# Attention and feed-forward layers in one program block, the first mish inside attention's last steps

## What was changed

Attention and feed-forward become functions that return one program for each engine, and one block runs them one behind the other, so that the engines no longer meet in between. The buffers of both layers now live at the same time, so those of the second are placed over dead ones of the first, and waits keep them apart: the slice loads wait for the last scores to be read, the gate load for the last values, and the first four slices have semaphores of their own. Table load, mish and low part of tile 0, and the rounding of slice 4 are called from inside attention's programs (`meanwhile`); slice 5 is rounded between the mish of tiles 1 and 2. The memset of `ones` goes from GpSimd to the start of VectorE's program.

The core of the diff, without changes of indentation:

```diff
+    shared.heads_at = nc.sbuf_base
         q_st = sb("q_st", [P, 4, S], F32R)
         k_hi = sb("k_hi", [P, 4, S], F32R)
         q_mask = sb("q_mask", [P, 4, S], F32R)
         k_mask = sb("k_mask", [P, 4, S], F32R)
+    shared.prob_at = nc.sbuf_base
+    prob = sb("prob", [P, 4, S])
...
+    shared.turned_at = nc.sbuf_base
+    p_turned = sb("p_turned", [P, 2, 2, QT, HS])
...
-        block = ctx.enter_context(nc.Block())
-
-        @block.sync
-        def _(sp):
+    def sync(sp):
...
             for u in range(4):
-                sp.dma_start(w_raw[:, u, :], slices[u, :, :]).then_inc(shared.slice_loaded[u], 16)
+            sp.dma_start(w_raw[:, u, :], slices[u, :, :]).then_inc(first_slices[u], 16)
+        sp.wait_ge(items_used, score_item(STEPS - 1) + 1)
...
                 if part == 2:
-                    last.then_inc(out_ready, 1)
+                last.then_inc(out_ready if c < CHUNKS - 1 else shared.values_done, 1)
...
             values(CHUNKS - 1, 2)
             reciprocals(CHUNKS - 1)
             pe.wait_ge(shared.slice_lo, 2)
             hidden_tile(pe, shared, shared.hid[1], 1, 0)
+        pe.wait_ge(shared.slice_lo, 3)
+        hidden_tile(pe, shared, shared.aux[0], 2, 0)
+        pe.wait_ge(normed, CHUNKS)
+        pe.wait_ge(x_lo_ready, PAIRS + 1)
...
+    def vector(dve, meanwhile):
...
+        dve.memset(shared.ones[:, :], 1.0).then_inc(shared.ones_ready, 1)
...
             invert(CHUNKS - 1)
             normalise(CHUNKS - 2)
+        meanwhile()
             normalise(CHUNKS - 1)
...
+    def scalar(act, meanwhile):
...
                 move_left(n)
                 if n + 2 < STEPS:
                     exponentials(n + 2)
+            if n + 3 == STEPS:
+                act.preload_act_table_set("mish")
...
             for n in range(STEPS):
                 step(n)
+        meanwhile()
             move_recips(CHUNKS - 1)
...
-        staged = sb("staged", [P, 4, 2 * NC])
-        w_hi_late = sb("w_hi_late", [P, 4, 2 * NC], F32R)
-        w_lo_late = sb("w_lo_late", [P, 4, 2 * NC], F32R)
+    staged = at("staged", [P, 4, 2 * NC], shared.heads_at)
+    w_hi_late = at("w_hi_late", [P, 4, 2 * NC], shared.heads_at + 32 * NC, F32R)
+    w_lo_late = at("w_lo_late", [P, 4, 2 * NC], shared.heads_at + 64 * NC, F32R)
...
-        g_hi = sb("g_hi", [P, 4, NC], F32R)
-        g_lo = sb("g_lo", [P, 4, NC], F32R)
-        out_sb = sb("out_sb", [P, TT, NC])
+    g_hi = at("g_hi", [P, 4, NC], shared.prob_at, F32R)
+    g_lo = at("g_lo", [P, 4, NC], shared.prob_at + 16 * NC, F32R)
+    out_sb = at("out_sb", [P, TT, NC], shared.turned_at)
...
             for u in range(4, 8):
                 load(u, u, static)
+        sp.wait_ge(shared.values_done, 1)
             sp.dma_start(gate_raw[:, :, :], w_gate).then_inc(gate_loaded, 16)
...
-            pe.wait_ge(slice_lo, 3)
-            hidden_tile(pe, shared, tile2_ps, 2, 0)
-
...
+    def first_scalar(act):
+        mish_high(act, 0, static_tile, hid[0])
+        slice_high(act, 4, static, None)
+
+    def scalar(act):
...
-            act.preload_act_table_set("mish")
-            mish_high(0, static_tile, hid[0])
-            slice_high(4, static, None)
-            mish_high(1, static_tile, hid[1])
-            mish_high(2, static_tile, tile2_ps)
-            for u in range(5, 8):
-                slice_high(u, static, None)
+        mish_high(act, 1, static_tile, hid[1])
+        slice_high(act, 5, static, None)
+        mish_high(act, 2, static_tile, tile2_ps)
+        for u in range(6, 8):
+            slice_high(act, u, static, None)
...
+    def first_vector(dve):
+        mish_low(dve, 0, static_tile, hid[0])
...
-                for k in range(M1):
+            for k in range(1 if first else 0, M1):
...
 def build(nc, q_t, k_t, v_p, proj_rows, mask_consts, slices, w_gate, out):
     with ExitStack() as ctx:
         shared = Shared(nc, ctx)
-        attention(nc, shared, q_t, k_t, v_p, proj_rows, mask_consts, slices)
-        feed_forward(nc, shared, slices, w_gate, out)
+        heads = attention(nc, ctx, shared, q_t, k_t, v_p, proj_rows, mask_consts, slices)
+        layers = feed_forward(nc, ctx, shared, slices, w_gate, out)
+        block = ctx.enter_context(nc.Block())
...
+        @block.scalar
+        def _(act):
+            heads.scalar(act, lambda: layers.first_scalar(act))
+            layers.scalar(act)
```

More of the change, by code:

```diff
@@ L10 @@
+from collections import namedtuple
 from contextlib import ExitStack
@@ L39, in round_high, with attention @@
     return pool.tensor_tensor(out, in_, one.to_broadcast(shape), ALU.mult)
-def attention(nc, shared, q_t, k_t, v_p, proj_rows, mask_consts, slices):
+def attention(nc, ctx, shared, q_t, k_t, v_p, proj_rows, mask_consts, slices):
     BH, _, S = q_t.shape
@@ new lines, in attention @@
+    pq_lo = sb("pq_lo", [P, 2, P], F32R)
+    pk_st = sb("pk_st", [P, 2, P], F32R)
+    consts = sb("mask_rows", [P, 6])
+    one = sb("one", [P, 1])
+    neg_max = sb("neg_max", [P, 4])
+    row_sum = sb("row_sum", [P, 2, 3, 2])
+    sum_eps = sb("sum_eps", [P, 6])
+    inv_sum = sb("inv_sum", [P, 6])
+    inv_wide = sb("inv_wide", [P, 3, 2, D])
+    inv_sb = sb("inv_sb", [P, HS])
+    o_norm = sb("o_norm", [P, S])
+    heads_loaded = [sem("heads_loaded0"), sem("heads_loaded1")]
+    v_loaded = [sem("v_loaded0"), sem("v_loaded1")]
@@ new lines, in attention @@
+    consts_loaded = sem("consts_loaded")
+    first_loaded = [sem(f"first_loaded{i}") for i in range(4)]
+    proj_ready = sem("proj_ready")
+    head_parts = sem("head_parts")
+    q_copied = [sem(f"q_copied{i}") for i in range(4)]
+    first_highs = sem("first_highs")
+    first_lows = sem("first_lows")
+    items_ready = sem("items_ready")
+    items_used = sem("items_used")
+    q_masked = sem("q_masked")
+    k_masked = sem("k_masked")
+    exps_ready = sem("exps_ready")
+    turns_ready = sem("turns_ready")
@@ new lines, in attention, with place @@
+    left_moved = sem("left_moved")
+    right_moved = sem("right_moved")
+    out_ready = sem("out_ready")
+    eps_added = sem("eps_added")
+    inv_ready = sem("inv_ready")
+    inv_spread = sem("inv_spread")
+    recips_ready = sem("recips_ready")
+    recips_moved = sem("recips_moved")
+    normed = sem("normed")
+    x_hi_ready = sem("x_hi_ready")
+    x_lo_ready = sem("x_lo_ready")
+    slice_highs = sem("slice_highs")
+    first_slices = [sem(f"first_slices{i}") for i in range(4)]
+    def place(n):
+        pair, s = divmod(n, PS)
+        return pair, s // 2, s % 2
@@ new lines, in tensor, with scores, bits, turn @@
+    def tensor(pe):
+        def scores(m):
+            pair, t, side = place(m)
+            slot, item = (2 * pair + side) % 4, score_item(m)
+            if t == 0:
+                h = 2 * pair + side
+                pe.wait_ge(head_parts, 4 * h + 4)
+                if h >= 2:
+                    pe.wait_ge(q_copied[h % 4], 16 * ((h - 2) // 4 + 1))
+                pe.wait_ge(q_masked, h + 1)
+                pe.wait_ge(k_masked, h + 1)
+            pe.wait_ge(items_used, item - 1)
+            q_cols = slice(t * P, (t + 1) * P)
+            for c in range(2):
+                k_cols = slice(c * HS, (c + 1) * HS)
+                dst = score_ps[item % 2][:, c, 0:HS]
+                pe.matmul(dst, q_st[:, slot, q_cols], k_hi[:, slot, k_cols], start=True, stop=False)
+                last = pe.matmul(dst, q_mask[:, slot, q_cols], k_mask[:, slot, k_cols], start=False, stop=True)
+            last.then_inc(items_ready, 1)
+        def bits(pair, side):
+            item = bits_item(pair, side)
+            if pair == 0:
+                pe.wait_ge(first_lows, 2 + 2 * side)
+            else:
+                pe.wait_ge(head_parts, 4 * (2 * pair + 1) + 4)
+            if item >= 2:
+                pe.wait_ge(items_used, item - 1)
+            for c in range(2):
+                cols = slice(c * HS, (c + 1) * HS)
+                parts = []
+                for j in range(2):
+                    slot = (2 * pair + j) % 4
+                    if side == 0:
+                        parts += [(pq_hi[:, j, :], q_st[:, slot, cols]), (pq_lo[:, j, :], q_st[:, slot, cols])]
+                    else:
+                        parts += [(pk_st[:, j, :], k_hi[:, slot, cols]), (pk_st[0:D, j, :], k_mask[0:D, slot, cols])]
+                for i, (w, x) in enumerate(parts):
+                    last = pe.matmul(score_ps[item % 2][:, c, 0:HS], w, x, start=(i == 0), stop=(i == 3))
+            last.then_inc(items_ready, 1)
+        def turn(n):
+            pe.wait_ge(exps_ready, n + 1)
+            for half, moved in ((0, left_moved), (1, right_moved)):
+                if n >= 1:
+                    pe.wait_ge(moved, n)
+                for kt in range(3):
+                    cols = slice((3 * half + kt) * P, (3 * half + kt + 1) * P)
+                    last = pe.transpose(turn_ps[half][:, kt * P:(kt + 1) * P], prob[:, n % 4, cols],
+                                        ident[:, :])
```

(221 more changed lines are left out.)

1276 lines of the change are left out of this document (497 added, 779 removed).

## The program it belongs to

```python
# attention: B=2, H=8, S=768, D=64; keys count only where the 6 hash bits agree
scores = np.where(mask, scale * np.matmul(q, k.transpose(0, 1, 3, 2)), -1000000000.0)
attn = np.exp(scores - np.max(scores, axis=-1, keepdims=True))
attn = attn / (np.sum(attn, axis=-1, keepdims=True) + 1e-09)
x = np.matmul(attn, v)                     # then laid out as 1536 tokens x 512

# feed-forward: 512 -> 2048 -> 512
h = x @ w_in
g = h * np.tanh(np.log1p(np.exp(h)))       # mish
x = g @ w_out

# experts: 8 of 512 -> 1024 -> 512, weighted by a doubly normalised gate P
for e in range(E):
    out += P[:, e:e + 1] * (np.maximum(x @ w1[e], 0.0) @ w2[e])
```

## Where the time went without the edit

| what | value |
|---|---|
| median of 3 runs (lowest, highest) | 1606.31 us (1605.83, 1609.23) |
| profiled execution: its own time / span | 1606.63 us / 1604.8 us |
| busy in the span: TensorE / weight load / VectorE / ScalarE / GpSimd | 99% / 80% / 29% / 29% / 24% |
| instructions, loads in DMA packets | 17875, 26400 packets, 81.89 MB |
| waits of TensorE from its list of waits: in attention's steps | 6.1 us in 7 (for p_turned), 3.7 us in 2 (for k_mask) |
| the same: at the start / at the seam | 2.7 us (pk_st) / 3.5 us (g_lo) |
| granted TensorE clock, 284 to 288 us / 296 to 300 us | 1.00 / 0.97 |
| attention's last transposes (L291), start and length | 272.37 us, 0.88 us |
| attention's last values (L306) and reciprocals (L319), start | 275.92 us, 279.94 us |
| ScalarE's first rounding of a slice behind the seam (L818), start | 287.41 us, after 0.98 us idle for the load |

### One profiled run, no edit

The page is one execution under the profiler, slowest core; times in us unless marked ns, Lnnn a source line. Parts: engine busy times, 40 slices in busy tenths (PEclk is TensorE's granted clock), DMA queues, the critical chain, the costliest instruction groups (busy, mean ns, idle before and its releaser), DMA issues.

```text
span 1604.8 us, 17875 instructions
## 1 busy us (share of the span) xinstructions
PE 1582.7 (99%) x7409; PEld 1279.9 (80%) x7409; DVE 461.4 (29%) x812; ACT 459.2 (29%) x750; POOL 386.7 (24%) x193
## 2 busy tenths in 40 slices
PE   8999999999999999999999999999999999999999
PEld 6776667788888878888888888888888888888887
DVE  6777775111111223221121211211112112112121
ACT  5666655544444411211121121121121112112110
POOL 4454353444444400210120040031021012004000
PEclk8999999999999999999999999999999999999999
DMA  4222220432322300110120020020011002001000
GB/s 151 65 84 80 69 73 1 158 99 92 105 92 94 104 0 1 54 52 0 32 74 0 12 94 0 1 79 27 1 53 53 0 28 77 0 7 47 27 27 27
DMA packets 26400, 81.89 MB, mean 51 GB/s; under 512 B 3152, under 2 KB 5328, under 8 KB 26320
## 3 DMA queue, kind: packets, MB, share of 16 engines
q1 hardware_dynamic: 26320, 80.76, 15.4%
HBM read 74.85 MB, written 3.15 MB: 49 GB/s over the span
## 4 chain that ended last, share of the span: by engine, by line
PE 81%; DVE 0%; ACT 0%; DMA 0%; issue 0%; DVEq 0%
PE wide_ps L543 13%; PE wide_ps L545 13%; PE wide_ps L544 13%; PE ps L768 11%; PE ps L770 11%; PE ps L769 11%; PE ps L697 3%; PE ps L698 3%; PE ps L699 3%; DMA staged<-slices 0%; DVE out_sb L970 0%; PE wide_ps L734 0%; PE wide_ps L733 0%; PE wide_ps L756 0%; ACT L886 0%; ACT w_hi_late L818 0%
## 5 line engine op out<-in xcount | busy, mean ns | idle before, releaser
L846 ACT ACTIVATE g_hi<-wide_ps 128x512 fp32r<-128x512 f32 x192 | 114.8, 598 | 870.8 <-PE wide_ps L545 870.8
L943 DVE SCALAR_TENSOR_TENSOR g_lo<-wide_ps,g_hi 128x512 fp32r<-128x512 f32 x192 | 132.8, 692 | 778.5 <-ACT g_hi L846 778.5
L656 POOL TENSOR_TENSOR w_lo_early<-staged,w_hi_early 128x1024 fp32r<-128x1024 f32 x52 | 124.4, 2392 | 773.7 <-ACT w_hi_early L818 773.7
L543 PE MATMUL wide_ps<-x_hi,w_hi_early 128*128 128x512 f32 x480 | 188.3, 392 | 3.9 <-DVE g_lo L921 3.5
L545 PE MATMUL wide_ps<-x_hi,w_lo_early 128*128 128x512 f32 x480 | 187.7, 391 | 0.0
L544 PE MATMUL wide_ps<-x_lo,w_hi_early 128*128 128x512 f32 x480 | 187.7, 391 | 0.0
L543 PE MATMUL wide_ps<-x_hi,w_hi_late 128*128 128x512 f32 x480 | 186.8, 389 | 0.0
L545 PE MATMUL wide_ps<-x_hi,w_lo_late 128*128 128x512 f32 x480 | 186.7, 389 | 0.0
L544 PE MATMUL wide_ps<-x_lo,w_hi_late 128*128 128x512 f32 x480 | 186.7, 389 | 0.0
L656 POOL TENSOR_TENSOR w_lo_late<-staged,w_hi_late 128x1024 fp32r<-128x1024 f32 x56 | 133.6, 2393 | 162.8 <-ACT w_hi_late L818 162.8
L768 PE MATMUL ps<-w_hi_late,g_hi 128*128 128x512 f32 x384 | 149.9, 390 | 0.0
(11 more groups left out here) (122 smaller groups left out, 2205.7 us busy)
## 6 DMA issues: line engine op xcount, KB each, us to landing
staged<-slices SPq DMA_DIRECT2D x108, 512.0 KB, 3.5
q_raw<-q_t SPq DMA_DIRECT2D x16, 384.0 KB, 3.1
k_raw<-k_t SPq DMA_DIRECT2D x16, 384.0 KB, 4.4
v_sb<-v_p SPq DMA_DIRECT2D x16, 192.0 KB, 2.5
out<-out_sb SPq DMA_DIRECT2D x12, 256.0 KB, 2.0
q_mask<-q_st SPq DMA_DIRECT2D x14, 192.0 KB, 2.9
w_raw<-slices SPq DMA_DIRECT2D x4, 512.0 KB, 6.4
gate_raw<-w_gate SPq DMA_DIRECT2D x1, 256.0 KB, 6.7
```

The lines of the kernel that those rows point to most:

```text
L543: pe.matmul(dst, w_hi[:, cols], shared.x_hi[:, c, xs], start=(c == 0), stop=False)
L656: pool.tensor_tensor(w_lo[u % 8], staged[:, u % 4, :], as_f32(w_hi[u % 8]), ALU.subtract)\
L846: act.activation(g_hi[:, j % 4, :], hid[j % 2][:, :], ACT.Relu).then_inc(expert_hi, 1)
L943: dve.scalar_tensor_tensor(out=g_lo[:, j % 4, :], in0=hid[j % 2][:, :], scalar=0.0, in1=as_f32(g_hi[:, j % 4, :]), op0=ALU.max, op1=ALU.su ...
```

## A guess before measuring

TensorE was taken to set the time; gains of 3.68 us (wait), 2.64 us (slow clock) and 0.33 us (meeting), less about 0.25 us for the table load, net 6.4 us, gave 1599.9 us, range 1598.3 to 1602.0.

## Timing with the edit

Run time went down by 0.55%.

| | kernel before | changed kernel |
|---|---|---|
| median (lowest to highest) of 5 runs each | 1606.86 us (1605.83 to 1610.51) | 1598.84 us (1598.10 to 1600.13) |
| ratio to the kernel before, 95% interval | | 0.9945 (0.9931 to 0.9960) |
| profiled execution: its own time / span | 1606.63 / 1604.8 us | 1598.84 / 1597.1 us |
| mean granted TensorE clock of that execution | 0.994 | 0.995 |

The changed kernel is faster. The 1606.3 us in what follows are the median of the first three of the five runs before. The ratio is worth 8.8 us of 1606.3 us, with an interval from 6.4 to 11.1 us; the medians are 8.0 us apart, and the means of the five runs, 1607.75 and 1598.91 us, 8.8 us.

The account below looks back on a forecast made before the run.

Parts of the forecast that it names:

- the step that failed: Whole kernel: the net of 6.4 us at the seam was taken as the whole difference, giving 1599.9 us, range 1598.3 to 1602.0.
- What bounds the kernel: Whole kernel: TensorE sets the time, busy 99% of the span and idle only twice where the two layers meet.
- The wait: Seam, before the third hidden tile's successor: TensorE's 3.52 us wait for tile 1's low part goes, removing 3.68 us.
- The clock: Seam, behind the long wait to 296.14 us: 13 steps take 3.05 us instead of 5.69 at half clock, 2.64 us gained.
- The meeting: Seam, at 283.96 us: the meeting of all engines costs TensorE 0.33 us, which the change gives back.
- The table load: End of attention: the 1.28 us load now stands ahead of ScalarE's copy that the transposes need, about 0.25 us lost.
- The slower rival: Attention loop: earlier slice loads and moved buffers stretch 96 steps by 0.1 us each, about 1609.5 us; chance of slower 0.03.

## Afterwards

### Why the gain came, and why the prediction put it too low

**The main cause.** The change took 6.74 us out of the seam between the two layers, from 28.51 to 21.77 us between the second-last transposes of attention and the first matmul of hidden tile 4. 3.69 us of it is TensorE's wait for the low part of tile 1, and 2.74 us is the stretch at half clock that followed that wait. The changed kernel's second trace has a seam of 21.78 us again. Against a trace with the seam as before in which the clock fell four matmuls later (27.45 us), the gain is 5.68 us. Behind the seam the kernels take 1306.1 to 1306.2 us alike. What the five runs of each kernel show beyond the 6.74 us did not come from the change as far as the traces tell (see the step that failed).

**What bounds the kernel: right.** The prediction held that TensorE sets the time and that it is idle only twice at the seam. In the changed kernel TensorE is busy for 99% of the span, and no wait is left at the seam but a new one of 0.29 us.

**The wait: right, with the right size.** It was read as 3.68 us, from ScalarE's late table load and its pause for a slice load ahead of tile 1; it gave 3.69 us. The forecast that tile 1's low part would end before tile 2 was through held too: it ended at 284.93 us and tile 3 started at 285.51 us. That both halves of the change act on this wait, and neither is needed in full, the prediction did not say. With one block but the mish left behind attention, the seam took 23.41 us, with a wait of 1.67 us; with the meeting put back but table load, mish and slice loads early, 22.35 us. Either alone gives over three quarters of the 6.74 us (5.10 and 6.16 us): the wait is short or gone, and in both traces the clock stayed at 1.00 at the seam. Both kernels kept the early slice loads, so the share of these is not shown. Two small slips changed nothing: tile 1's end and the 1.95 us add up to 285.6 us, where 285.8 us was written, and the loads of slices 4 to 7 started 16.0 us sooner (267.91 against 283.91 us) instead of about 14.

**The clock: right.** The prediction tied the half-speed stretch to the wait and priced it at 2.64 us; it gave 2.74 us. The 0.10 us are in the pace: 0.235 us for a step at full speed was read over 11 steps of which the first, behind the meeting, is slower, and the changed kernel takes 0.227 us. That the size came out so near is partly luck, since with the same wait of 3.5 us, in a kernel with only the buffer order and a memset moved, the slow stretch cost 1.70 us. With 15 extra matmuls in the wait and nothing removed, the seam shrank from 28.51 to 25.98 us and the kernel was 2.9 us faster (ratio 0.9982, 0.9972 to 0.9991), with the DMA engines at 0.99 of the window and the granted clock at 1.00, the 2.4 GHz level. So the idle time brought the fall to 1.2 GHz, and not the load on the DMA engines. The Trainium skill's page "TensorE: Matmul & The Clock Gate", section "HAM oscillation — how this bites in real kernels", prices a slow stretch as its length times one minus 1.2/2.4. The trace agrees: 5.69 us in the trace before would cost 2.85 us by that rule, an estimate, against 2.74 us measured.

**The meeting: right, a little small.** Priced at the 0.33 us that the profile calls idle, it gave 0.49 us start to start. Put back alone, it cost 0.58 us.

**The table load: right, a little small.** A loss of 0.25 us was forecast, 0.37 us measured, 0.29 us of it as a wait. The Trainium skill's page "ScalarE: Activation LUTs", section "What ACT_TABLE_LOAD costs", gives about 1283 ns for the load and about 1380 ns for a drain. The trace agrees on the load, 1.28 us. It shows no drain here: the load started 0.02 us after the instruction ahead of it ended (269.79 to 269.81), and the copy behind it 0.01 us after its end.

**The slower rival: not seen.** It had earlier slice loads and moved buffers stretch attention's 96 steps by 0.1 us each. The added loads wait for the last scores, so they could not touch the steps, and the loop's steady part took 160.96 us before and 161.04 us in the changed kernel.

**The step that failed: the sum as the whole difference, with the time ahead of the seam and the spread of the executions put at nothing.** The prediction took its net of 6.4 us, worked out of one trace, off the 1606.31 us of three runs, and let the range end 8.0 us below them, at 1598.3 us. At the seam the net was 0.3 us small (6.74 us). But the ratio of 0.9945 is worth 8.8 us, or 1597.5 us from those 1606.31 us, beyond the range, although the changed kernel's own median was 1598.84 us. So the seam alone would have kept the forecast inside its range, and what took it out is time that the prediction's sum had no term for. The 8.8 us are made up as follows. The two profiled executions, 1606.63 and 1598.84 us, are 7.8 us apart: 6.74 us at the seam, and 1.00 us ahead of it, which was there before attention's first scores started (18.59 against 17.53 us). The last 1.0 us lies in executions without a trace: the five of the kernel before average 1607.75 us, 1.1 us above the profiled one, those of the changed kernel 1598.91 us. The second measurement of the changed kernel gave 0.9955, 7.2 us.

The time up to the seam, which the prediction took as fixed, was anywhere from 269.18 to 272.50 us in seven traces. Other idle times stand there, some at the start (2.65 and 3.19 us in the trace before) and one of 3.3 us near 240 us, each with a slow stretch of its own. At the start the clock fell to 0.50 in all seven, for a longer or a shorter time, and the first scores started between 17.53 and 19.99 us. Behind the wait of 3.3 us it fell to 0.50 in five, the trace before among them, and stayed at 1.00 in two, the changed kernel's second trace among them; that makes 1.6 to 2.6 us. The kernel before has run from 1601.81 to 1611.10 us with no edit at all. A range around a comparison of so few executions of two such kernels had to reach at least 0.8 us further down, to 1597.5 us.

Windows near 240 us, of the trace before, and then of the changed kernel's second trace:

```profile
242.00:244.00 2.00, 2.00 (x10) 1.91 (x10) 0.97 (x2) 0.78 (x4) 2.00 (x2) 0.50 0.00 0
```

```profile
240.00:244.00 4.00, 2.79 (x22) 2.75 (x23) 3.33 (x7) 2.86 (x6) 3.92 (x3) 1.00 0.00 0
```

**What stays open.** The 1.00 us ahead of the seam in the first pair of traces looks like chance. The buffer order and the memset are the only differences in the diff that act there. Alone they gave a ratio of 0.9992 (0.9983 to 1.0001), and in the five traces that have both, the first scores started at 17.53, 19.15, 19.64, 19.86 and 19.99 us, in the two without them at 18.59 and 19.17 us. A small steady gain is not ruled out, as that interval allows up to 2.7 us. Not known either is what decides whether the clock falls behind the wait near 240 us, and when it falls behind the long wait at the seam. Both intervals of the changed kernel, 6.4 to 11.1 and 5.1 to 9.3 us, hold the 6.74 us of the seam.

### What to carry to other kernels

An idle time of the engine that bounds a kernel may have to be priced twice: once for itself and, with TensorE, once for the slow clock behind it. Here 3.5 us of waiting cost 2.7 us more in one trace and 1.7 us more in another, and a wait of 1.67 us at the same place cost nothing more in its one trace; so half a remedy that shortens the wait can bring most of the gain, and filling a wait shows the second price by itself. Where two layers follow each other, look at what the next engine in the chain still has in its queue when the layer ends: a table load, a load's arrival and a rounding stood ahead of the one tile that TensorE needed. And before a few microseconds are forecast as a share of a long kernel, look at how far executions of the unchanged kernel lie apart, and whether a clock that falls in some of them and not in others explains it. Two traces that agree at one mark can have come there by different ways: split the time ahead of the mark before the agreement is read as a cause.

### What the runs showed of the hardware that was not expected

- The fall of the clock is not fixed to the moment at which TensorE resumes. Behind the same wait of 3.5 us it was at 0.50 from the first matmul in one trace (13 steps in 5.69 us) and fell only after four full-pace matmuls in another, where the seam took 1.06 us less. Behind the wait of 3.3 us near 240 us it fell in five traces and in two not. Waits of 1.67 us at the seam and 1.0 us in the gate brought no fall in the traces at hand.
- That wait near 240 us has a cause of its own. Two small VectorE instructions that scale the key mask take 1.16 us together in the steady loop and 4.86 us while GpSimd splits the first weight slices, as VectorE's timeline of the kernel before shows, with GpSimd's rows of the same time behind it:

```profile
40.86 1.16 DVE L389 TENSOR_SCALAR k_mask<-k_bits,mask_rows 64x768 fp32r<-64x768 bf16 x2
...
234.03 4.86 DVE L389 TENSOR_SCALAR k_mask<-k_bits,mask_rows 64x768 fp32r<-64x768 bf16 x2
...
235.93 2.54 POOL L237 TENSOR_TENSOR w_lo_early<-w_raw,w_hi_early 128x1024 fp32r<-128x1024 f32 x1
...
240.41 0.55 PE L291 MATMUL ps<-ident,prob 128*128 128x128 f32 x3 [3.31 <-DVE p_turned L397]
```

  The Trainium skill's page "SBUF — State Buffer", section "SBUF: two separate sides", says that a port pair is shared between GpSimd and those VectorE instructions that run in a two-port mode or have two inputs in SBUF, and that whichever instruction starts first holds it to its end while the other is blocked. The trace agrees in kind: one instruction of this line ranges from 0.62 to 2.70 us, and GpSimd's beside it takes 2.54 us. Whether the line runs in a two-port mode no trace shows, and no run took GpSimd's work away from there, so the cause is argued and not shown.
